# Windowed attention: scores per head as 64-row products, and one PSUM bank each for two kinds of transposes

**Trace summary.** The page is one execution under the profiler, slowest core; times in us unless marked ns, Lnnn a source line. Parts: engine busy times, 40 slices in busy tenths (PEclk is TensorE's granted clock), DMA queues, the critical chain, the costliest instruction groups (busy, mean ns, idle before and its releaser), DMA issues.

```text
span 618.5 us, 7528 instructions
## 1 busy us (share of the span) xinstructions
PE 576.8 (93%) x2808; PEld 471.0 (76%) x2808; DVE 277.3 (45%) x457; ACT 270.9 (44%) x483; POOL 235.3 (38%) x151
## 2 busy tenths in 40 slices
PE   1999999939899999999999999899999998999997
PEld 0899999927688776888888876678888885888886
DVE  8677777745927786222001778622200124242001
ACT  2666666634755656433211565653312223353110
POOL 7533222213343334444344333353344333343441
PEclk9999999977999999999999999999999998999999
DMA  5645455022222221323224322233322432122321
GB/s 101 139 94 96 95 117 116 1 76 84 80 69 94 77 69 68 125 80 102 103 91 149 94 76 68 69 102 103 102 74 97 140 114 88 38 99 102 91 79 69
DMA packets 91669, 56.13 MB, mean 91 GB/s; under 512 B 50160, under 2 KB 83952, under 8 KB 91632
## 3 DMA queue, kind: packets, MB, share of 16 engines
q1 hardware_dynamic: 88032, 52.47, 29.2%
q10 hardware_dynamic: 3600, 3.16, 1.5%
HBM read 52.47 MB, written 3.15 MB: 90 GB/s over the span
## 4 chain that ended last, share of the span: by engine, by line
PE 70%; DVE 16%; ACT 8%; issue 4%; DMA 1%; POOL 0%; ACTq 0%; DVEq 0%; POOLq 0%
PE bank L594 9%; PE bank L581 7%; PE bank L583 7%; PE bank L652 7%; PE bank L655 7%; PE bank L651 7%; DVE x_f L906 4%; DVE relu L921 3%; PE bank L554 3%; ACT whi L733 3%; PE bank L553 3%; PE bank L613 2%; PE bank L610 2%; PE bank L609 2%; PE bank L484 2%
## 5 line engine op out<-in xcount | busy, mean ns | idle before, releaser
L473 POOL TENSOR_TENSOR wlo<-raw,whi 128x1024 fp32r<-128x1024 f32 x78 | 186.8, 2395 | 304.1 <-ACT whi L733 304.1
L733 ACT ACTIVATE whi<-raw 128x1024 fp32r<-128x1024 f32 x78 | 82.3, 1055 | 163.6 <-PE bank L655 98.4
L581 PE MATMUL bank<-z_hi,whi 128*128 128x512 f32 x192 | 78.0, 406 | 5.4 <-ACT whi L733 3.4
L935 DVE SCALAR_TENSOR_TENSOR up_lo<-bank,up_hi 128x512 fp32r<-128x512 f32 x48 | 33.2, 692 | 104.9 <-ACT up_hi L779 104.9
L583 PE MATMUL bank<-z_lo,whi 128*128 128x512 f32 x192 | 78.1, 407 | 0.2 <-DVE z_lo L947 0.2
L655 PE MATMUL bank<-wlo,up_hi 128*128 128x512 f32 x192 | 75.8, 395 | 0.0
L652 PE MATMUL bank<-whi,up_lo 128*128 128x512 f32 x192 | 75.8, 395 | 0.0
L651 PE MATMUL bank<-whi,up_hi 128*128 128x512 f32 x192 | 75.8, 395 | 0.0
L586 PE MATMUL bank<-up_hi,whi 128*128 128x512 f32 x144 | 58.9, 409 | 14.9 <-ACT up_hi L751 12.4
L968 DVE SCALAR_TENSOR_TENSOR x_tok<-bank,rstd,x_tok 128x512 f32<-128x512 f32 x12 | 8.3, 747 | 121.3 <-PE bank L655 121.3
L588 PE MATMUL bank<-up_lo,whi 128*128 128x512 f32 x144 | 58.4, 406 | 0.2 <-DVE up_lo L909 0.2
(11 more groups left out here) (124 smaller groups left out, 1007.8 us busy)
## 6 DMA issues: line engine op xcount, KB each, us to landing
raw<-in_moe_w_ch SPq DMA_DIRECT2D x48, 512.0 KB, 3.3
raw<-in_moe_w_k SPq DMA_DIRECT2D x12, 512.0 KB, 3.4
raw<-in_moe_w_v SPq DMA_DIRECT2D x12, 512.0 KB, 3.6
q_raw<-in_q SPq DMA_DIRECT2D x32, 96.0 KB, 2.6
k_raw<-in_k SPq DMA_DIRECT2D x32, 96.0 KB, 2.4
v_cur<-in_v SPq DMA_DIRECT2D x16, 192.0 KB
raw<-in_moe_w_r SPq DMA_DIRECT2D x6, 512.0 KB, 3.5
out<-x_tok ACTq DMA_DIRECT2D x12, 256.0 KB, 2.3
```

The costliest lines, as they stand in the source:

```text
L473: po.tensor_tensor(wlo[u % 2][:, :], raw[u % 2][:, :], whi[u % 2][:, :].bitcast(F32), ALU.subtract).then_inc(w_lo, 1)
L581: pe.matmul(o, hi[:, a], z_hi[:, c, :], start=c == 0, stop=False, skip_group_check=True)
L733: ac.activation(whi[u % 2][:, :], raw[u % 2][:, :], ACT.Copy).then_inc(w_hi, 1)
```

**Starting point.**

| | before |
|---|---|
| median of 3 runs | 619.96 us (619.49 to 620.44) |
| profiled execution, its time | 620.32 us |
| its span in the profile | 618.5 us |
| granted TensorE clock, mean | 0.978 |
| TensorE busy | 576.8 us (93%) |
| VectorE, ScalarE, GpSimd busy | 277.3, 270.9, 235.3 us |

**Task.**

```python
def _attn_ref(q, k, v, n_global, n_local):          # B, H, S, D = 2, 8, 768, 64
    scores = np.matmul(q, k.transpose(0, 1, 3, 2)) / np.sqrt(D)
    rel = np.arange(S)[:, None] - np.arange(S)[None, :]
    is_global = np.arange(S)[None, :] < n_global
    is_local = (rel >= 0) & (rel < n_local)
    dist = np.where(is_global & ~is_local, float(n_local), np.abs(rel))
    scores = scores - slopes[:, None, None] * dist
    scores = np.where(is_global | is_local, scores, -1e9)
    a = np.exp(scores - scores.max(-1, keepdims=True))
    return np.matmul(a / (a.sum(-1, keepdims=True) + 1e-9), v)

def reference(...):
    x = heads_side_by_side(_attn_ref(...))           # (2, 768, 512)
    return _moe2_ref(_moe_ref(x, ...), ...)
```

**Change tried.** The high and low keys of both heads now lie in one tile on 128 partitions, 64 per head, without the zero halves that kept the heads apart in a 128-row product. Each score product becomes two, one per head, of 64 rows and up to 232 columns, which write to two banks; a score tile has two banks, and two score tiles four. Transposed probabilities have one bank, and so have the query, key and output transposes: a use of either waits until the one before has been emptied. The key split is one instruction instead of two, the zero fills are gone, and GpSimd copies half the elements. The rest of the diff renumbers semaphore counts.

```diff
-        k_hi, k_lo = ([ab(f"{n}{i}", [P, 2, NT, WG], F32R) for i in range(2)] for n in ("k_hi", "k_lo"))
+        k_hi, k_lo = ([ab(f"{n}{i}", [P, NT, WG], F32R) for i in range(2)] for n in ("k_hi", "k_lo"))
...
-        S_BANK, P_BANK, O_BANK, T_BANK = (0, 1), (2, 3), (4, 5), (6, 7)
+        S_BANK, P_BANK, O_BANK, T_BANK = ((0, 2), (2, 4)), 4, (5, 6), 7
...
-        def t_bank(use):
-            return bank[:, T_BANK[use % 2], :]
+        def t_bank():
+            return bank[:, T_BANK, :]
...
         def score_view(n):
             w = WG if n % NT else P
-            return bank[:, S_BANK[n % 2], 0:2 * w].rearrange("p (u w) -> p u w", u=2)
+            first, end = S_BANK[n % 2]
+            return bank[:, first:end, 0:w]
 
         def pT_view(n):
-            return bank[:, P_BANK[n % 2], :].rearrange("p (u s q) -> p u s q", u=2, s=2)
+            return bank[:, P_BANK, :].rearrange("p (u s q) -> p u s q", u=2, s=2)
...
-            copies = [(tile[:, :, to, G:G + L], own[:, :, fr, P - L:P])]
+            copies = [(tile[:, to, G:G + L], own[:, fr, P - L:P])]
...
-            for n, x in enumerate((k_lo[0], k_hi[1], k_lo[1])):
-                po.wait_ge(pool_const, POOL_ZERO + 4 + 2 * n)
-                po.memset(x[D:P, 0, :, :].bitcast(F32), 0.0).then_inc(pool_const, 1)
-                po.wait_ge(pool_const, POOL_ZERO + 5 + 2 * n)
-                po.memset(x[0:D, 1, :, :].bitcast(F32), 0.0).then_inc(pool_const, 1)
...
         def pe_qk_transposes(pe, pair, part):
...
-            if use >= 2:
-                pe.wait_ge(t_free, use - 1)
+            if use:
+                pe.wait_ge(t_free, use)
...
         def pe_x_transposes(pe, grp):
             use = T_USE[("x", grp)]
             pe.wait_ge(norm, grp + 1)
-            pe.wait_ge(t_free, use - 1)
+            pe.wait_ge(t_free, use)
...
         def pe_scores(pe, n):
...
-            pe.matmul(o, ident_b[:, :], (bias0 if t == 0 else bias)[:, 2 * hp:2 * hp + 2, :], start=True, stop=False, skip_group_check=True)
-            pe.matmul(o, q_hi[slot][:, cols], k_hi[slot][:, :, t, keys], start=False, stop=False, skip_group_check=True)
-            pe.matmul(o, q_hi[slot][:, cols], k_lo[slot][:, :, t, keys], start=False, stop=False, skip_group_check=True)
-            pe.matmul(o, q_lo[slot][:, cols], k_hi[slot][:, :, t, keys], start=False, stop=True, skip_group_check=True).then_inc(s_full, 1)
+            table = bias0 if t == 0 else bias
+            for u in range(2):
+                pe.matmul(o[:, u, :], ident_b[:, :], table[:, 2 * hp + u, :], start=True, stop=False, skip_group_check=True)
+            for x, y in ((q_hi, k_hi), (q_hi, k_lo), (q_lo, k_hi)):
+                for u in range(2):
+                    rows = slice(u * D, (u + 1) * D)
+                    ins = pe.matmul(o[:, u, :], x[slot][rows, cols], y[slot][rows, t, keys], start=False, stop=x is q_lo, skip_group_check=True)
+            ins.then_inc(s_full, 1)
 
         def pe_prob_transposes(pe, n):
...
-            if n >= 2 and on_dve(n - 2):
-                pe.wait_ge(pT_dve, PT_DVE[n - 2])
-            elif n >= 2:
-                pe.wait_ge(pT_act, PT_ACT[n - 2])
+            if n and on_dve(n - 1):
+                pe.wait_ge(pT_dve, PT_DVE[n - 1])
+            elif n:
+                pe.wait_ge(pT_act, PT_ACT[n - 1])
...
             else:
-                for u in range(2):
-                    t3 = t_bank(use)[u * D:(u + 1) * D, 0:3 * P].rearrange("p (t k) -> p t k", t=3)
-                    ins = ac.activation(own_keys(k_hi, pair, u, t0), t3, ACT.Copy)
-                ins.then_inc(k_hi_done, 1)
+                t3 = t_bank()[:, 0:3 * P].rearrange("p (t k) -> p t k", t=3)
+                ac.activation(own_keys(k_hi, pair, t0), t3, ACT.Copy).then_inc(k_hi_done, 1)
...
-            ve.memset(k_hi[0][D:P, 0, :, :].bitcast(F32), 0.0).then_inc(const, 1)
-            ve.memset(k_hi[0][0:D, 1, :, :].bitcast(F32), 0.0).then_inc(const, 1)
```

More of the change, by code:

```diff
@@ L126, in windowed_attention_mlp @@
         d_v = [sem(f"d_v{slot}") for slot in range(2)]
-        q_hi_done, k_hi_done, k_own, k0_hi, k0_lo, k_far = (sem(n) for n in ("q_hi_done", "k_hi_done", "k_own", "k0_hi", "k0_lo", "k_far"))
+        q_hi_done, k_hi_done, k0_hi, k0_lo, k_far = (sem(n) for n in ("q_hi_done", "k_hi_done", "k0_hi", "k0_lo", "k_far"))
         t_full, t_free = sem("t_full"), sem("t_free")
@@ L143, in windowed_attention_mlp @@
         d_out = [sem(f"d_out{i}") for i in range(TT)]
-        POOL_IDENT, POOL_REL, POOL_COL, POOL_ZERO, POOL_FIRST_ZEROS, POOL_ALL = 2, 3, 4, 5, 11, 15
-        C_ZEROS, C_REL, C_DIST0, C_ALL = 8, 9, 22, 27
+        POOL_IDENT, POOL_REL, POOL_COL, POOL_ZERO, POOL_ALL = 2, 3, 4, 5, 9
+        C_IDENT, C_DIST0, C_ALL = 6, 20, 25
         TAB_HEADS, TAB_ALL, POOL_TAB_ALL = 4, 6, 12
-        S_BANK, P_BANK, O_BANK, T_BANK = (0, 1), (2, 3), (4, 5), (6, 7)
+        S_BANK, P_BANK, O_BANK, T_BANK = ((0, 2), (2, 4)), 4, (5, 6), 7
         LAG_T, LAG_V, LAG_X = 2, 3, 7
@@ L183, in windowed_attention_mlp, with own_keys @@
         PT_DVE = [sum(on_dve(m) for m in range(n + 1)) for n in range(TILES)]
-        def own_keys(x, pair, u, t0):
-            return x[pair % 2][u * D:(u + 1) * D, u, t0:t0 + 3, G + L:WG]
+        def own_keys(x, pair, t0):
+            return x[pair % 2][:, t0:t0 + 3, G + L:WG]
         def far_copies(x, pair, part):
             tile = x[pair % 2]
-            own = tile[:, :, :, G + L:WG].bitcast(F32)
+            own = tile[:, :, G + L:WG].bitcast(F32)
             to, fr = (slice(1, 4), slice(0, 3)) if part == 2 else (slice(4, NT), slice(3, NT - 1))
-            copies = [(tile[:, :, to, G:G + L], own[:, :, fr, P - L:P])]
+            copies = [(tile[:, to, G:G + L], own[:, fr, P - L:P])]
             if part == 2:
-                copies.append((tile[:, :, 1:NT, 0:G], own[:, :, 0:1, 0:G].broadcast_to([P, 2, NT - 1, G])))
+                copies.append((tile[:, 1:NT, 0:G], own[:, 0:1, 0:G].broadcast_to([P, NT - 1, G])))
             return copies
@@ L200, in zeros_like @@
         def zeros_like(x):
-            return zero[:, :].unsqueeze(2).unsqueeze(3).broadcast_to(list(x.shape))
+            return zero[:, :].unsqueeze(2).broadcast_to(list(x.shape))
         VU, KU, RU, CU, YU = 4, 4, 2, 8, 8
@@ L391, in load_qk @@
             if pair >= 2:
-                sp.wait_ge(k_own, pair - 1)
+                sp.wait_ge(t_full, T_USE[("qk", pair - 2, 3)] + 1)
             for part in (0, 2, 1, 3):
@@ L480, in pe_qk_transposes @@
             pe.wait_ge(pool_const, POOL_IDENT)
-            if use >= 2:
-                pe.wait_ge(t_free, use - 1)
+            if use:
+                pe.wait_ge(t_free, use)
             for j in range(3):
-                ins = pe.transpose(t_bank(use)[:, j * P:(j + 1) * P], tile[:, t0 + j, :, :].rearrange("p u d -> p (u d)"), ident[:, :])
+                ins = pe.transpose(t_bank()[:, j * P:(j + 1) * P], tile[:, t0 + j, :, :].rearrange("p u d -> p (u d)"), ident[:, :])
             ins.then_inc(t_full, 1)
@@ L489, in pe_x_transposes @@
             pe.wait_ge(norm, grp + 1)
-            pe.wait_ge(t_free, use - 1)
+            pe.wait_ge(t_free, use)
             for j in range(3):
-                ins = pe.transpose(t_bank(use)[:, j * P:(j + 1) * P], x_tok[grp % 2][:, j, :, :].rearrange("p u d -> p (u d)"), ident[:, :])
+                ins = pe.transpose(t_bank()[:, j * P:(j + 1) * P], x_tok[grp % 2][:, j, :, :].rearrange("p u d -> p (u d)"), ident[:, :])
             ins.then_inc(t_full, 1)
@@ L500, in pe_scores @@
             if pair == 0:
-                pe.wait_ge(pool_const, POOL_FIRST_ZEROS)
-                pe.wait_ge(const, C_ZEROS)
+                pe.wait_ge(const, C_IDENT)
                 pe.wait_ge(tab, TAB_HEADS)
@@ L701, in act_split @@
                 cols = slice(t0 * P, (t0 + 3) * P)
-                ac.activation(q_hi[slot][:, cols], t_bank(use)[:, 0:3 * P], ACT.Copy, scale=D ** -0.5).then_inc(q_hi_done, 1)
+                ac.activation(q_hi[slot][:, cols], t_bank()[:, 0:3 * P], ACT.Copy, scale=D ** -0.5).then_inc(q_hi_done, 1)
             else:
-                for u in range(2):
-                    t3 = t_bank(use)[u * D:(u + 1) * D, 0:3 * P].rearrange("p (t k) -> p t k", t=3)
-                    ins = ac.activation(own_keys(k_hi, pair, u, t0), t3, ACT.Copy)
-                ins.then_inc(k_hi_done, 1)
+                t3 = t_bank()[:, 0:3 * P].rearrange("p (t k) -> p t k", t=3)
+                ac.activation(own_keys(k_hi, pair, t0), t3, ACT.Copy).then_inc(k_hi_done, 1)
                 if pair == 0:
-                    ac.wait_ge(const, C_ZEROS)
                     ac.wait_ge(k_hi_done, K_SPLIT[(0, part)])
@@ L850, in dve_split @@
                 ve.wait_ge(q_hi_done, Q_SPLIT[(pair, part)])
-                ve.scalar_tensor_tensor(q_lo[slot][:, cols], t_bank(use)[:, 0:3 * P], D ** -0.5, q_hi[slot][:, cols].bitcast(F32),
```

(20 more changed lines are left out.)

**Effect.** Change in run time: +11.4%.

The changed kernel takes 692.78 us (median of four runs, 686.82 to 701.79) against 620.2 us (619.49 to 620.65). The ratio, 1.114 with a 95% interval of 1.105 to 1.123, leaves out the slowest run, 701.79 us, which is over 1.5% above the fastest. The profiled execution took 689.92 us, with a span of 688.1 us and a mean granted clock of 0.931.

The account below looks back on a forecast made before the run. TensorE was taken to bound the attention stage; with one transpose bank, 2.68 us plus scores gave 3.2 or 3.5 us per tile against 2.22, so 37 links added 37 or 48 us to 620.2: 667 us predicted, range 640 to 710.

Parts of the forecast that it names:

- The loop: Attention stage: single query, key and output transpose bank makes each tile wait for emptying, 2.68 us plus scores against 2.22 us.
- The scores: Each attention tile's score products, about 0.83 us before: 0.53 us with both heads at once, otherwise about unchanged.
- Heads side by side: Both heads' 64-row score products run at once in the array: 0.53 us, 3.2 us per tile, 37 us lost in all.
- 37 links: Iterations 7 to 42 and two earlier pairs of the attention stage, each losing 1.0 or 1.3 us: 37 or 48 us.
- heads in a row: The two heads' score products run one after the other: 3.5 us per tile against 2.22, 48 us lost in all.
- The clock: An idle TensorE may be granted a lower clock, which would only add time; no size given.
- Both only add: A lower granted clock and narrow products at more passes per column can only lengthen the time; no size given.
- The rival: Emptying keeps pace with TensorE and both heads run at once: 48 x 0.3 = 14 us off, 606 us; faster 0.05.
- The start: Zero fills saved before the first scores gain nothing, as the bank's four first uses follow each other; no size given.

**Why the prediction was right.**

The prediction was 667 us, 640 to 710, slower; measured were 692.78 us against 620.2. Direction, range and main cause were right; the point was 26 us too low, since it held nothing for the lower clock.

**The loop (right).** It was forecast that one bank for query, key and output transposes closes a loop per tile: transposes, next scores, probability transposes, their copy, high part, low part, next transposes. That is the main cause of the measured loss. A single transpose bank put alone into the kernel before took 699.93 us; two such banks given back to the changed kernel, at the cost of one output bank, took 623.8 us; and with one bank, but ScalarE and VectorE emptying it ahead of the probability copies and the maximum, 627.47 us. The terms were about right: 0.39 us for the transposes (0.33 said), 1.24 us to the high part (1.19), 0.52 and 0.71 us for the rest (1.16 with semaphores). One link in three goes another way than was said: behind output transposes VectorE copies probabilities, takes the maximum of the next scores and only then empties the bank, and the next use comes after 3.78 us (84.28 to 88.06).

**The scores (the term that was mis-sized).** Heads side by side were put at 0.53 us, against 0.83 before. They do run side by side: the pairs of 232-column products follow each other after 0.11 us, half of the 0.21 us between two products of 464 columns before. Yet from the bias product to the next transpose 0.81 to 0.82 us pass, as before. The products do not begin until 0.29 us after the bias products' start, with 0.19 us in which no weights are loaded, and the 128-row work behind them begins about 0.2 us after the last pair, its weights loaded only then. The Trainium skill (TensorEngine Tiling (Array Packing), Key Properties) says that a change of tiling mode drains TensorE; the trace agrees, with 0.19 us of idle loads at the change into 64 rows. So the saving of 0.3 us per tile never came, the loop took 3.58 us and not 3.2, and 37 links cost 37 x (3.58 - 2.30) = 47 us (2.30 us is the mean of six tiles before, 85.57 to 99.40 us; the forecast took one tile, 2.22 us). The forecast had two sums: 37 us with heads side by side, 48 us with heads in a row. Its point, 620 + 47, lies at the second. Heads ran side by side and the loop was as long as in the second case all the same; that the point held this cost was luck.

**The clock (named, but left out of the sum).** "Both only add" was said of a lower clock and of narrow products at more passes. The narrow products take no more passes, as the 0.11 us per pair show. The clock did fall: six tiles took 29.21 us where it was mostly 1.2 GHz and 21.50 us at 2.4 GHz, and with idle products that kept TensorE busy the kernel took 677.56 us, 15 us less. By the tile starts in the profiled execution, the tiles in the two stretches at the lower clock took 17 to 21 us more than the same tiles at 2.4 GHz: 8.4 us more from 43.77 to 77.49 us, and 9 to 12 us more from 152.96 to 190.09 us, an estimate, since the last five tiles have their like only in the other kernels. 47 us and these make 64 to 68 of the 69 us by which the MLPs start later. This is the step that failed: a cost that follows from the waits was called possible, and given no number. The spread goes with it in part: 686.82 us at a mean clock of 0.935, 695.64 us at 0.909; with the idle products the runs still spread over about 10 us. What made the clock fall when it did stays open: ahead of the first fall, at about 44.6 us, TensorE had waited 1.42 us for the bank, and it waited as long ahead of 94.88 us, where the clock stayed at 2.4 GHz; from 100 to 120 us it was busy for only 13.89 of 20 us, and kept 2.4 GHz too.

**The rival (fell).** The strongest case for the other side was that the emptying keeps pace, the heads run beside each other and 14 us come off, 606 us. It fell twice: the waits for the bank are there, 31.5 us in the trace, and with two transpose banks given back, where none of them is left, the kernel is at 623.8 us, since the scores save nothing.

**The start.** It was forecast that the zero fills saved lie beside the path, since the four first uses of the single bank now follow each other. That was about right: scores begin only 1.9 us earlier (14.62 against 16.52 us). With two transpose banks they begin at 11.05 us, so the single bank takes back 3.6 of 5.5 us.

**Not separated.** No run gives the transposed probabilities their second bank back alone. With two transpose banks given back, six tiles take 14.89 us against 13.83 before. Of these 1.06 us about 0.5 are the products' own, over half of that in the pair's first tile, and 0.35 the wait for the single output bank that this run has; so little is left for the single bank of transposed probabilities, and no wait for it stands among TensorE's waits, there or in the run with the bank emptied first.

**What to carry to other kernels.**

Before two buffers become one, write down the chain from one use to the next through every engine's queue, and compare it with the time per step: here 3.6 against 2.3 us. The buffer count and the place of the emptying in the consumers' queues are two ways to open the same loop; the second needs no memory. Where TensorE begins to wait, put a number on the lower clock as well: here keeping TensorE busy gave back 15 of 73 us.

**What the runs showed of the hardware.**

Two 64-row products on different halves of the rows run at the same time (a pair of 232 columns each per 0.11 us, against 0.21 us for 464 columns in one product of 128 rows), but going from 128-row to 64-row products and back costs about what three such pairs save: 0.82 us against 0.83 us for the scores. With 128 columns each it costs more than they save: 0.68 us against 0.46 us.

The granted clock of the profile can read 1.00 where products take twice as long. In the changed kernel early on, the stretch (with a later one at the lower clock) and the bias products of two tiles in it:

```profile
20.00:40.00 20.00, 16.80 (x129) 14.21 (x129) 8.98 (x22) 9.50 (x27) 2.68 (x6) 1.00 0.04 7
...
46.00:50.00 4.00, 3.65 (x19) 2.85 (x20) 1.63 (x5) 0.80 (x2) 0.00 (x0) 0.50 0.42 94
```

```profile
25.36 0.59 PE L514 MATMUL bank<-bias,ident_b 128*128 128x232 bf16 x2
...
28.84 0.36 PE L514 MATMUL bank<-bias,ident_b 128*128 128x232 bf16 x2
```

0.59 us is the duration of the same products at 48.28 us, where the clock is recorded as 0.50; 0.36 us is that at the full clock. The 64-row pairs behind them follow each other after 0.21 us (26.24 to 26.45) in the first tile and 0.11 us (29.34 to 29.45) in the second. So the clock's row should be read with the duration of one product beside it, above all at the start of a run.
